# A delta rule woven into two MLPs: the attention's output computed transposed, in four column quadrants

## The chip, the cores and the metric

The kernel runs on one core of a Trainium2 chip. Its five engines run side by side and meet at semaphores: TensorE (PE; its weight loads are listed apart as PEld), VectorE (DVE), ScalarE (ACT), GpSimd (POOL) and SyncE (SP), whose queue issues the DMAs. The metric is the device time of one execution in microseconds (us). Before the change it is 1210.52 us, the median of three runs (1199.71 to 1212.69).

## What is computed

Inputs are q, k, v of 4 batches, 8 heads, 768 tokens and 48 features, and beta. The attention is a delta rule, token by token; its output is the input of a first MLP (ELU), and that of a second one (a sigmoid GELU), with 384 features and 2048 hidden units each:

```python
for t in range(S):
    y[:, :, t] = np.einsum('bhd,bhde->bhe', q[:, :, t], state)
    v_old = np.einsum('bhde,bhd->bhe', state, k_n[:, :, t])
    state = state + bt * np.einsum('bhd,bhe->bhde', k_n[:, :, t], v[:, :, t] - v_old)
x = y.transpose(0, 2, 1, 3).reshape(B * S, H * D)
h = x @ w_in;  g = elu(h);            x = g @ w_out      # first MLP
h = x @ w_in2; g = h * sig(1.702 * h); y = g @ w_out2    # second MLP
```

## The kernel before

The 768 tokens are taken in 6 blocks of 128. Within a block the recurrence is solved in closed form: the 128 tokens are four sub-blocks of 32 (SUBS, SUB), and `u`, the corrected values of a batch's 8 heads, comes out of a triangular solve. The MLPs run on the 512 tokens of a block (4 batches of 128) in 32 steps per block (STEPS): steps 0 to 15 are the 16 slices of 128 hidden units of the first MLP, 16 to 31 those of the second. A step has two products per slice, each of 9 matmuls of 128x128 by 512 columns (high and low parts of weights and data, in fp32r): `first_product` (h_ps, L834) and `second_product` (y_ps, L850). On TensorE step s issues the first product of step s+1 and the second product of step s-1, 18 large matmuls; `weave` puts the small matmuls of the attention of the next block between them. So block `it` carries the attention of block `it+1`; the attention of block 0 stands alone ahead of everything (the prologue), and block 5 carries none.

The attention's stages and their steps are a table, `make_schedule`. Steps 20 to 30 hold, per batch b, `chain(b)`: two `couple` stages, `solve`, three `sweep` stages, then `y` (L783, L786), `state` (L795) and `xT` (L805); the batches are skewed by one rank each and spread evenly over those steps. `PRODUCTS` says how many small matmuls a stage has, and so how `weave` spreads them and how `halves` splits a step's stages on ScalarE and VectorE, which handle some in the same step and hold the rest for the next one. A stage writes one of 3 PSUM banks (`slot`); the bank's former user must have been read out first (`take`).

- `solve` multiplies the inverse by the residual r_sb and ScalarE copies the result to u_sb, which lies in the memory of `lanes`. A `sweep` corrects rows of u_sb for up to three sub-blocks: its matmuls have 32 weight columns and write 32 PSUM rows each, in different column quadrants; VectorE subtracts.
- `y` computes a batch's output with tokens on the partitions: for each of 4 head pairs one matmul of q by the state (96 columns), and two of the masked q-k products by u (48 columns), added up in PSUM. ScalarE copies it to y_sb (L444). `xT` transposes it in three matmuls (L805); ScalarE and VectorE split that into x_hi (L450) and x_lo (L623), the data of the first MLP.

In block 0 the MLP weights arrive raw: SP loads w_raw (a ring of RAW_RING buffers, L285 and L286), ScalarE rounds it to the high part (`split_high`, L461), GpSimd subtracts for the low part (`split_low`, L383), and SP stores both in DRAM (L291), from where later blocks load them (L303). `split_high(s+2)` stands in ScalarE's step s behind the activation and the copy to g_hi, ahead of the attention's stages. SP's step s of block 0 is in this order:

```python
if s + AHEAD < STEPS:
    store_parts(s + AHEAD)            # waits for split_low(s + 2)
if s + RAW_RING < STEPS:
    sp.wait_ge(w_lo_ready, s + 1)
    load_weights(s + RAW_RING)
```

## Time and profile before

| | |
|---|---|
| runs | 1199.71, 1210.52, 1212.69 us |
| profiled execution | 1204.16 us, its span 1202.4 us |
| busy share of the span | PE 94%, PEld 77%, DVE 57%, ACT 37%, POOL 9% |
| chain that ended last | PE 81%, DVE 10%, issue 4%, ACT 3%, DMA 1% |
| large matmuls | L834 and L850, 1728 each |

The chain that ended last is followed back from the last instruction to whatever released each step of it; an engine's share of it is the share of the span in which nothing but that engine held the end up. In the timelines below a row is a run of like instructions: start in us from the span's start, duration, engine, line, operation, output<-inputs, shapes, count, and in brackets the idle time before it with what ended it. Each fp32 matmul of the attention stands in the trace as two records, one per pass.

### The profile page before, as it was taken

Reading aid. Unit: us, or ns where it says so; the run is one execution under the profiler, and the core shown is the slowest. Engines: PE = TensorE matmul, PEld = TensorE weight load, DVE = VectorE, ACT = ScalarE, POOL = GpSimd, SP = SyncE. Lnnn points to the kernel's source line nnn. Section 1 sums busy time; section 2 is a strip of 40 time slices with the busy share of each in tenths; the row PEclk is TensorE's granted clock in tenths of the full one; section 3 lists DMA queues with packets and bytes.
Section 4 is the critical chain, followed back from the end, with each engine's and each line's share of the span. In section 5 each row is a group of like instructions: output and inputs, shape, how many; then the busy total and the mean of one; then the engine's idle time right before and its main releaser. Section 6 shows DMA issues by size and latency. Waiting matters only on the chain.

```text
span 1202.4 us, 19180 instructions
## 1 busy us (share of the span) xinstructions
PE 1127.4 (94%) x6940; PEld 923.3 (77%) x6940; DVE 684.9 (57%) x1559; ACT 448.7 (37%) x674; POOL 114.0 (9%) x56
## 2 busy tenths in 40 slices
PE   5379988899999999999999989999999999999998
PEld 4278666788878788768878867878877878888887
DVE  5654589733569734367853367863366862344433
ACT  2322545533344432335342225442235452233422
POOL 5012243342000010000000000001000000000000
PEclk9589999999999999999999999999999999999999
DMA  5003666654866533656543476553375653367673
GB/s 158 1 1 85 230 199 219 205 181 132 238 184 193 162 94 105 135 196 185 170 132 97 112 218 169 158 168 99 103 211 158 184 149 104 104 172 210 182 203 114
DMA packets 79551, 183.97 MB, mean 153 GB/s; under 512 B 9056, under 2 KB 26464, under 8 KB 79456
## 3 DMA queue, kind: packets, MB, share of 16 engines
q1 hardware_dynamic: 79456, 182.68, 52.9%
q8 instruction: 62, 1.02, 0.4%
q14 instruction: 33, 0.27, 0.1%
HBM read 152.76 MB, written 29.88 MB: 152 GB/s over the span
## 4 chain that ended last, share of the span: by engine, by line
PE 81%; DVE 10%; issue 4%; ACT 3%; DMA 1%; POOL 0%; DVEq 0%; SPq 0%; ACTq 0%
PE h_ps L834 30%; PE y_ps L850 29%; PE slot L711 4%; PE slot L765 3%; PE slot L755 3%; PE slot L786 3%; PE slot L775 2%; DVE lanes L576 2%; DVE inv_lane L582 2%; PE slot L783 2%; PE slot L744 1%; PE slot L795 1%; DVE gq L542 1%; ACT tinv_t L431 1%; DVE g_sb L641 1%
## 5 line engine op out<-in xcount | busy, mean ns | idle before, releaser
L834 PE MATMUL h_ps<-x_hi,w_hl 128*128 128x512 f32 x1152 | 395.6, 419 | 15.4 <-POOL w_hl L383 12.1
L850 PE MATMUL y_ps<-g_hi,w_hl 128*128 128x512 f32 x1152 | 398.9, 414 | 0.0
L834 PEld LDWEIGHTS h_ps<-x_hi,w_hl 128*128 128x128 f32 x1152 | 208.3, 191 | 61.5 <-POOL w_hl L383 15.7
L850 PEld LDWEIGHTS y_ps<-g_hi,w_hl 128*128 128x128 f32 x1152 | 214.2, 190 | 39.5 <-issue 5.0
L850 PE MATMUL y_ps<-g_lo,w_hl 128*128 128x512 f32 x576 | 237.1, 412 | 0.0
L834 PE MATMUL h_ps<-x_lo,w_hl 128*128 128x512 f32 x576 | 235.4, 415 | 0.0
L475 ACT CAST g_hi<-g_sb 128x512 fp32r<-128x512 f32 x192 | 119.1, 620 | 277.0 <-DVE g_sb L641 169.1
L655 DVE TENSOR_TENSOR g_lo<-g_sb,g_hi 128x512 fp32r<-128x512 f32 x192 | 137.3, 715 | 85.2 <-ACT g_hi L475 84.7
L646 DVE TENSOR_TENSOR g_sb<-h_ps,e_sb 128x512 f32<-128x512 f32 x96 | 66.3, 690 | 146.5 <-ACT e_sb L470 146.2
L834 PEld LDWEIGHTS h_ps<-x_lo,w_hl 128*128 128x128 f32 x576 | 109.8, 191 | 18.9
L850 PEld LDWEIGHTS y_ps<-g_lo,w_hl 128*128 128x128 f32 x576 | 109.1, 189 | 18.6
L470 ACT ACTIVATE e_sb<-h_ps 128x512 f32<-128x512 f32 x96 | 57.5, 599 | 146.1 <-PE h_ps L834 145.8
L609 DVE TENSOR_TENSOR lanes<-lanes,slot 32x384 f32<-32x384 f32 x72 | 39.8, 553 | 103.6 <-PE slot L775 103.1
L468 ACT ACTIVATE e_sb<-h_ps 128x512 f32<-128x512 f32 x96 | 57.2, 596 | 83.3 <-PE h_ps L834 82.7
L542 DVE TENSOR_TENSOR gq<-slot,mask 128x512 f32<-128x512 f32 x96 | 61.7, 685 | 40.0 <-PE slot L711 40.0
L582 DVE TENSOR_TENSOR inv_lane<-inv_lane,lanes 128x120 f32<-128x120 f32 (+27 forms) x354 | 83.2, 276 | 0.2
L638 DVE TENSOR_SCALAR e_sb<-e_sb 128x512 f32<-128x512 f32 x96 | 40.5, 421 | 73.0 <-ACT e_sb L468 67.1
L755 PEld LDWEIGHTS slot<-tinv_t,gq 128*96 128x96 f32 x384 | 59.7, 171 | 27.7 <-issue 14.0
L576 DVE TENSOR_TENSOR lanes<-inv_lane,lanes 128x120 f32<-128x120 f32 (+27 forms) x354 | 77.5, 260 | 0.2
L765 PEld LDWEIGHTS slot<-r_sb,tinv_t 128*128 128x128 f32 x384 | 68.1, 190 | 9.1
L383 POOL TENSOR_TENSOR w_hl<-w_raw,w_hl 128x768 fp32r<-128x768 f32 x32 | 60.6, 1896 | 145.4 <-ACT w_hl L461 145.4
L786 PEld LDWEIGHTS slot<-lanes,gq 128*128 128x128 f32 x384 | 68.5, 190 | 7.3
(68 smaller groups left out, 1118.5 us busy)
## 6 DMA issues: line engine op xcount, KB each, us to landing
w_hl<-w_parts SPq DMA_DIRECT2D x320, 384.0 KB, 3.2
w_parts<-w_hl SPq DMA_DIRECT2D x32, 768.0 KB, 4.4
w_raw<-w_in SPq DMA_DIRECT2D x32, 192.0 KB, 4.4
w_raw<-w_out SPq DMA_DIRECT2D x32, 192.0 KB, 4.2
k_sb<-k_tok SPq DMA_DIRECT2D x6, 768.0 KB, 5.9
kq_t<-q_t SPq DMA_DIRECT2D x12, 384.0 KB, 7.2
v_sb<-v_tok SPq DMA_DIRECT2D x6, 768.0 KB, 8.0
y_out<-out_sb SPq DMA_DIRECT2D x18, 256.0 KB, 3.3
```

What stands on the lines that cost most here:

```text
L383: nc.gpsimd.tensor_tensor(w_hl[:, :, s % SPLIT_RING, 1, :], w_raw[:, s % RAW_RING, :].rearrange("p (m n) -> p m n", m=2), w_hl[:, :, s % S ...
L475: nc.scalar.copy(g_hi[:, g_buffer(s), :], g_sb[:]).then_inc(g_hi_ready, 1)
L542: nc.vector.tensor_tensor(gq[:, bass.DynSlice(4 * (i // 2) + i % 2, 2, step=2), :, :].rearrange("p h a t -> p h (a t)"), ps[:].rearrange(" ...
L576: multiplied.append(link(nc.vector.tensor_tensor(runs[n], inv_lane[:, js, k].unsqueeze(2).to_broadcast([P, width, below]), g_lane[:, k, k ...
L582: part_done[n] = link(nc.vector.tensor_tensor(rest, rest, runs[n], ALU.add))
L646: nc.vector.tensor_tensor(g_sb[:], h_ps[s % 2][:], e_sb[:], ALU.mult).then_inc(g_ready, 1)
L655: nc.vector.tensor_tensor(g_lo[:, g_buffer(s), :], g_sb[:], g_hi[:, g_buffer(s), :].bitcast(F32), ALU.subtract).then_inc(g_lo_ready, 1)
L755: last = nc.tensor.matmul(ps[0:P - SUB, a * P + SUB:(a + 1) * P], gq[:, 4 * i + a, 0, 0:P - SUB], tinv_t[:, 4 * i + a, SUB:], start=True, ...
L765: last = nc.tensor.matmul(ps[:, a * D:(a + n) * D], tinv_t[:, h, :], r_sb[:, h:h + n, :].rearrange("p h e -> p (h e)"), start=True, stop=True)
L786: last = nc.tensor.matmul(ps[:, o + D * half:o + D * half + D], gq[:, 2 * p + half, 1, :], u_sb[:, 2 * p + half, :], start=False, stop=hal ...
L834: last = nc.tensor.matmul(h_ps[s % 2][:], w_hl[:, 0, ring, w, c * P:(c + 1) * P], x[:, m, c, :], start=(c, n) == order[0], stop=(c, n) == ...
L850: last = nc.tensor.matmul(y_ps[c][:], w_hl[:, 1, ring, w, cols], g[:, g_buffer(s), :], start=f == 0 and n == 0, stop=f == FC - 1 and n == 2)
```

## The change

`y` and `xT` become one stage, `yT`, that computes the output with features on the partitions. Weights and data change sides: 32 columns of the state or of u are the weights, and q or the masked q-k products, 128 tokens wide, move. Four heads write the four column quadrants of one PSUM bank. Of a head's 48 features 32 go to the first two groups of 128 rows; the remaining 16 of two heads make up a quadrant of the third group, which takes three products per quadrant and not two, with zeros in u's padding. The rows of the first MLP's w_in are put in the new order on the host (`feature_rows`). A stage has 28 matmuls and they stand in one piece (no `yield`; PRODUCTS is 0). The copy to y_sb and the three transposes go. u_sb becomes a tile of its own with 64 columns per head, cleared once on VectorE, which also takes r_sb's place; the solve's matmuls take one head each, 48 columns. Against the memory this takes, RAW_RING goes from 4 to 3. A chain now has 8 ranks and not 9, so that the stages of steps 20 to 30 are spread anew.

```diff
-RAW_RING, SPLIT_RING = 4, 4
+RAW_RING, SPLIT_RING = 3, 4
-                + [("y", b), ("state", b), ("xT", b)])
+                + [("yT", b), ("state", b)])
...
-        u_sb = lanes[:, 0:HEADS * D].rearrange("p (h e) -> p h e", e=D)
-        r_sb = sb("r_sb", [P, HEADS, D])
+        u_sb = sb("u_sb", [P, HEADS, HALF])
+        u_pair = u_sb[:].rearrange("p (a h) e -> p a (h e)", h=2)
-        y_sb = r_sb[:].rearrange("p (b h) e -> p b (h e)", b=B)
...
-                if stage == "y":
-                    ps = filled(act, "y", i, it)
-                    nc.scalar.copy(y_sb[:, i, :], ps[:, 0:HD]).then_inc(slot_read_act, 1)
-                if stage == "xT":
-                    ps = filled(act, "xT", i, it)
+                if stage == "yT":
+                    ps = filled(act, "yT", i, it)
...
             nc.vector.memset(zero[:], 0.0).then_inc(consts_dve, 1)
+            nc.vector.memset(u_sb[:], 0.0).then_inc(consts_dve, 1)
...
                     for a in range(H):
                         h = i * H + a
-                        n = min(2, H - a)
-                        last = nc.tensor.matmul(ps[:, a * D:(a + n) * D], tinv_t[:, h, :],
-                                                r_sb[:, h:h + n, :].rearrange("p h e -> p (h e)"), start=True, stop=True)
+                        last = nc.tensor.matmul(ps[:, a * D:(a + 1) * D], tinv_t[:, h, :], u_sb[:, h, 0:D],
+                                                start=True, stop=True)
...
-                if stage == "y":
-
-                    for a in range(PAIRS_B):
-                        p, o = PAIRS_B * i + a, a * 2 * D
-                        nc.tensor.matmul(ps[:, o:o + 2 * D], kq_t[:, p, 1, :], state[:, p, :], start=True, stop=False)
-                        yield
-                        for half in range(2):
-                            last = nc.tensor.matmul(ps[:, o + D * half:o + D * half + D], gq[:, 2 * p + half, 1, :],
-                                                    u_sb[:, 2 * p + half, :], start=False, stop=half == 1)
-                            if half == 1 and a == PAIRS_B - 1:
-                                last.then_inc(slot_filled, 1)
-                            yield
+                if stage == "yT":
+
+                    for c in range(DC):
+                        cols = slice(c * P, (c + 1) * P)
+                        for operand in range(2 if c < DC - 1 else 3):
+                            for quad in range(SUBS):
+                                out = ps[SUB * quad:SUB * quad + SUB, cols]
+                                if c < DC - 1:
+                                    h = i * H + SUBS * c + quad
+                                    p, e = h // 2, h % 2 * (D - SUB)
+                                    lhs = (state[:, p, h % 2 * D + e:h % 2 * D + e + SUB], u_sb[:, h, e:e + SUB])[operand]
+                                else:
+                                    p = i * PAIRS_B + quad
+                                    h = 2 * p + (operand == 2)
+                                    lhs = (state[:, p, SUB:2 * SUB], u_pair[:, p, SUB:2 * SUB],
+                                           u_pair[:, p, D:D + SUB])[operand]
+                                rhs = kq_t[:, p, 1, :] if operand == 0 else gq[:, h, 1, :]
+                                last = nc.tensor.matmul(out, lhs, rhs, start=operand == 0,
+                                                        stop=operand == (1 if c < DC - 1 else 2))
+                    last.then_inc(slot_filled, 1)
...
-                if stage == "xT":
-
-                    for c in range(DC):
-                        last = nc.tensor.transpose(ps[:, c * P:(c + 1) * P], y_sb[:, i, c * P:(c + 1) * P], ident[:])
```

How the rows of TensorE move is seen in the middle of the loop over blocks, in the first step that makes an output. Before, this is step 25, here from the last third of `y` of batch 0 to the sweep behind it:

```order
L786 MATMUL slot<-lanes,gq 128x48
L850 MATMUL y_ps<-g_hi,w_hl 128x512
L786 MATMUL slot<-lanes,gq 128x48
L850 MATMUL y_ps<-g_hi,w_hl 128x512
L783 MATMUL slot<-state,kq_t 128x96
L850 MATMUL y_ps<-g_lo,w_hl 128x512
L786 MATMUL slot<-lanes,gq 128x48
L850 MATMUL y_ps<-g_hi,w_hl 128x512
L786 MATMUL slot<-lanes,gq 128x48
L850 MATMUL y_ps<-g_hi,w_hl 128x512
L246 REGISTER_ALU
L775 MATMUL slot<-lanes,gq 32x48 x24
```

In the changed kernel it is step 26 (lines are about 9 higher: L842 and L858 are the large products, L783 the sweep, L804 the new stage):

```order
L842 MATMUL h_ps<-x_hi,w_hl 128x512
L257 REGISTER_ALU x2
L804 MATMUL slot<-kq_t,state 32x128 x4
L804 MATMUL slot<-gq,u_sb 32x128 x4
L804 MATMUL slot<-kq_t,state 32x128 x4
L804 MATMUL slot<-gq,u_sb 32x128 x4
L804 MATMUL slot<-kq_t,state 32x128 x4
L804 MATMUL slot<-gq,u_sb 32x128 x8
L257 REGISTER_ALU
L783 MATMUL slot<-u_sb,gq 32x48 x24
L842 MATMUL h_ps<-x_hi,w_hl 128x512
```

The small products of the output no longer stand one by one between large ones; they stand in one piece, directly ahead of the sweep.

On the SP queue the second place is the program's start. Before, these are the DMAs from the last two raw loads ahead of block 0 to the first one inside it (k_sb are the next keys, w_parts the stores of split weights, kq_t, beta and v_sb the next block's inputs):

```order
L285 DMA w_raw<-w_in 128x384
L286 DMA w_raw<-w_out 128x384
L285 DMA w_raw<-w_in 128x384
L286 DMA w_raw<-w_out 128x384
L270 DMA k_sb<-k_tok 128x1536
L291 DMA w_parts<-w_hl 256x1x768 x2
...
L291 DMA w_parts<-w_hl 256x1x768
L285 DMA w_raw<-w_in 128x384
L286 DMA w_raw<-w_out 128x384
```

In the changed kernel the same stretch reads:

```order
L296 DMA w_raw<-w_in 128x384
L297 DMA w_raw<-w_out 128x384
L281 DMA k_sb<-k_tok 128x1536
L302 DMA w_parts<-w_hl 256x1x768 x2
...
L302 DMA w_parts<-w_hl 256x1x768
L296 DMA w_raw<-w_in 128x384
L297 DMA w_raw<-w_out 128x384
```

One load fewer stands ahead of block 0 (weights 0 to 2 and not 0 to 3). Inside it the rows are the same, a store and then a load per step, but the load behind the store of weights 2 is now that of weights 3 and not 4, and so on.

## Rows read from the trace of the kernel before

**Rows 1.** Busy time by stretch, blocks 0 and 3: us, PE, PEld, DVE, ACT, POOL.

```profile
114.90:316.90 202.00, 186.47 (x1131) 149.34 (x1131) 127.35 (x256) 92.78 (x137) 65.17 (x32) 0.97 0.63 195
693.30:881.80 188.50, 182.86 (x1150) 149.56 (x1149) 110.61 (x260) 70.63 (x107) 8.18 (x2) 1.00 0.54 152
```

**Rows 2.** Timeline of PE: starts of two steps without attention.

```profile
752.37 0.62 PE L834 MATMUL h_ps<-x_hi,w_hl 128*128 128x512 f32 x2
...
756.45 0.39 PE L834 MATMUL h_ps<-x_hi,w_hl 128*128 128x512 f32 x1
```

**Rows 3.** Timeline of PE in step 25 of block 3: y products and a sweep.

```profile
840.03 0.48 PE L850 MATMUL y_ps<-g_hi,w_hl 128*128 128x512 f32 x1
840.35 0.31 PE L786 MATMUL slot<-lanes,gq 128*128 128x48 f32 x2
840.48 0.47 PE L850 MATMUL y_ps<-g_hi,w_hl 128*128 128x512 f32 x1
840.80 0.35 PE L783 MATMUL slot<-state,kq_t 128*128 128x96 f32 x2
840.93 0.48 PE L850 MATMUL y_ps<-g_lo,w_hl 128*128 128x512 f32 x1
...
841.84 0.48 PE L850 MATMUL y_ps<-g_hi,w_hl 128*128 128x512 f32 x1
842.25 0.88 PE L775 MATMUL slot<-lanes,gq 96*32 96x48 f32 x48
843.06 0.50 PE L850 MATMUL y_ps<-g_lo,w_hl 128*128 128x512 f32 x1
```

**Rows 4.** Timeline of PE: a sweep with two quadrants, then transposes.

```profile
851.88 0.87 PE L775 MATMUL slot<-lanes,gq 96*32 96x48 f32 x32
852.68 0.51 PE L834 MATMUL h_ps<-x_hi,w_hl 128*128 128x512 f32 x1
...
853.05 0.48 PE L834 MATMUL h_ps<-x_hi,w_hl 128*128 128x512 f32 x1
```

**Rows 5.** Groups of instructions of DVE: line, out<-in, count, busy us, mean ns.

```profile
L674 DVE MEMSET tinv_t<- 128x4096 f32 x1 | 3.5, 3472 | 0.8 <-issue 0.8
```

**Rows 6.** Timeline of PE in the prologue: first y stage, sweep, first large product.

```profile
92.42 0.43 PE L783 MATMUL slot<-state,kq_t 128*128 128x96 f32 x2
...
95.20 0.88 PE L775 MATMUL slot<-lanes,gq 96*32 96x48 f32 x48
...
112.53 0.70 PE L834 MATMUL h_ps<-x_hi,w_hl 128*128 128x512 f32 x2 [0.66 <-ACT x_hi L450]
```

**Rows 7.** Timeline of SP's DMA issues in block 0.

```profile
194.26 0.52 SPq L291 DMA_DIRECT2D w_parts<-w_hl  x1
...
195.47 0.97 SPq L286 DMA_DIRECT2D w_raw<-w_out  x1
```

**Rows 8.** Timeline of POOL in block 0: the low halves of weights 2, 14, 16.

```profile
118.12 1.81 POOL L383 TENSOR_TENSOR w_hl<-w_raw,w_hl 128x768 fp32r<-128x768 f32 x1 [23.72 <-ACT w_hl L461]
...
192.23 2.00 POOL L383 TENSOR_TENSOR w_hl<-w_raw,w_hl 128x768 fp32r<-128x768 f32 x1 [2.86 <-ACT w_hl L461]
...
202.22 1.87 POOL L383 TENSOR_TENSOR w_hl<-w_raw,w_hl 128x768 fp32r<-128x768 f32 x1 [3.14 <-ACT w_hl L461]
```

**Rows 9.** Timeline of ACT in block 0: the high half of weights 16.

```profile
201.30 0.84 ACT L461 CAST w_hl<-w_raw 128x768 fp32r<-128x768 f32 x1 [0.18 <-DMA w_raw<-w_out]
```

**Rows 10.** Line L286, raw loads in block 0 (28 of them).

```profile
DMA to landing us min/median/max: 3.5/4.2/5.8
```

**Rows 11.** Groups of instructions of POOL in block 0.

```profile
L383 POOL TENSOR_TENSOR w_hl<-w_raw,w_hl 128x768 fp32r<-128x768 f32 x30 | 57.0, 1901 | 145.4 <-ACT w_hl L461 145.4
```

**Rows 12.** DMA issues of the page: count, KB each, us to landing.

```profile
w_hl<-w_parts SPq DMA_DIRECT2D x320, 384.0 KB, 3.2
```

**Rows 13.** Timeline of PE: a wait for split weights in block 0.

```profile
155.80 0.74 PE L834 MATMUL h_ps<-x_hi,w_hl 128*128 128x512 f32 x2 [2.97 <-POOL w_hl L383]
```

**Rows 14.** Busy time of a stretch behind that wait; granted clock after POOL's count.

```profile
156.90:160.40 3.50, 3.50 (x10) 2.76 (x9) 3.50 (x4) 1.95 (x3) 1.66 (x1) 0.51 1.00 308
```

More of the change, by code:

```diff
@@ L32 @@
 CREDIT = 1
-CONSTS_POOL, CONSTS_DVE = 9, 4
+CONSTS_POOL, CONSTS_DVE = 9, 5
 BANKS = 3
@@ L97 @@
 STAGES = [x for s in range(STEPS) for x in SCHEDULE[s]]
-EMPTIED_BY = {"kT": "act", "gram": "dve", "resid": "dve", "couple": "act", "solve": "act", "y": "act",
-              "state": "dve", "xT": "dve", "sweep": "dve"}
+EMPTIED_BY = {"kT": "act", "gram": "dve", "resid": "dve", "couple": "act", "solve": "act", "yT": "dve",
+              "state": "dve", "sweep": "dve"}
 SLOTS = [x for x in STAGES if x[0] in EMPTIED_BY]
@@ L106 @@
 PRODUCTS = {"sourc": 0, "clear": 0, "lanes": 0, "place": 0, "colum": 0, "inver": 0, "kT": 4, "gram": 0.5,
-            "resid": PAIRS_B, "coupl": 4, "solve": H, "sweep": 1, "y": 3 * PAIRS_B, "state": PAIRS_B, "xT": DC}
+            "resid": PAIRS_B, "coupl": 4, "solve": H, "sweep": 1, "yT": 0, "state": PAIRS_B}
 def products_of(stages):
@@ L131, in halves, with feature_rows @@
     return stages[:n], stages[n:]
+def feature_rows():
+    rows = []
+    for c in range(DC - 1):
+        for quad in range(SUBS):
+            h = SUBS * c + quad
+            rows += [h * D + h % 2 * (D - SUB) + n for n in range(SUB)]
+    for p in range(PAIRS_B):
+        rows += [2 * p * D + SUB + n for n in range(D - SUB)] + [(2 * p + 1) * D + n for n in range(D - SUB)]
+    return rows
 def g_buffer(s):
@@ L439, in attention @@
                     ps = filled(act, "solve", i, it)
[L440 removed]
+                    nc.scalar.copy(u_sb[:, i * H:(i + 1) * H, 0:D],
                                    ps[:, 0:HD].rearrange("p (h e) -> p h e", e=D)).then_inc(slot_read_act, 1)
[L442 to L446 removed]
+                if stage == "yT":
+                    ps = filled(act, "yT", i, it)
                     if not isinstance(it, int):
@@ L600, in attention @@
                     dve.wait_ge(v_in, it * 16 + 16)
-                    nc.vector.tensor_tensor(r_sb[:, heads, :], v_sb[:, heads, :],
+                    nc.vector.tensor_tensor(u_sb[:, heads, 0:D], v_sb[:, heads, :],
                                             ps[:, 0:HD].rearrange("p (h e) -> p h e", e=D),
@@ L608, in attention @@
                         rows, own = slice(SUB * r, SUB * r + SUB), slice(b * H, (b + 1) * H)
-                        last = nc.vector.tensor_tensor(u_sb[rows, own, :], u_sb[rows, own, :],
+                        last = nc.vector.tensor_tensor(u_sb[rows, own, 0:D], u_sb[rows, own, 0:D],
                                                        ps[rows, 0:HD].rearrange("p (h e) -> p h e", e=D), ALU.subtract)
@@ L723, in attention @@
                           "sweep": [("solve", i)] * (i < B) + [("sweep", i - 1)] * (i > 0),
-                          "y": [("sweep", i + SUBS - 2)], "state": [], "xT": [("y", i)]}[stage]
+                          "yT": [("sweep", i + SUBS - 2)], "state": []}[stage]
                 if stage == "gram":
@@ L775, in attention @@
                             last = nc.tensor.matmul(ps[rows, a * D:(a + 1) * D], gq[0:P - SUB, h, 0, rows],
-                                                    u_sb[0:P - SUB, h, :], start=True, stop=True)
+                                                    u_sb[0:P - SUB, h, 0:D], start=True, stop=True)
                     last.then_inc(slot_filled, 1)
                     yield
-                if stage == "y":
-                    for a in range(PAIRS_B):
-                        p, o = PAIRS_B * i + a, a * 2 * D
-                        nc.tensor.matmul(ps[:, o:o + 2 * D], kq_t[:, p, 1, :], state[:, p, :], start=True, stop=False)
-                        yield
-                        for half in range(2):
-                            last = nc.tensor.matmul(ps[:, o + D * half:o + D * half + D], gq[:, 2 * p + half, 1, :],
-                                                    u_sb[:, 2 * p + half, :], start=False, stop=half == 1)
-                            if half == 1 and a == PAIRS_B - 1:
-                                last.then_inc(slot_filled, 1)
-                            yield
+                if stage == "yT":
+                    for c in range(DC):
+                        cols = slice(c * P, (c + 1) * P)
+                        for operand in range(2 if c < DC - 1 else 3):
+                            for quad in range(SUBS):
+                                out = ps[SUB * quad:SUB * quad + SUB, cols]
[12 more added lines that the diff above has]
+                    last.then_inc(slot_filled, 1)
@@ L796, in attention @@
                                                 kn[:, 2 * p:2 * p + 2, :].rearrange("p h d -> p (h d)")[:, 0:HALF + D],
-                                                u_sb[:, 2 * p:2 * p + 2, :].rearrange("p h e -> p (h e)"),
-                                                start=True, stop=True)
+                                                u_sb[:, 2 * p:2 * p + 2, 0:D], start=True, stop=True)
                         if a == PAIRS_B - 1:
-                            last.then_inc(slot_filled, 1)
-                        yield
-                if stage == "xT":
-                    for c in range(DC):
-                        last = nc.tensor.transpose(ps[:, c * P:(c + 1) * P], y_sb[:, i, c * P:(c + 1) * P], ident[:])
-                        if c == DC - 1:
                             last.then_inc(slot_filled, 1)
@@ L829, in first_product @@
                     if s == 0 and (c, n) == (0, 2):
-                        emptied(pe, "xT", B - 1, it)
+                        emptied(pe, "yT", B - 1, it)
                     if s == FC and n != 1:
@@ L942 @@
         "w_in": np.ascontiguousarray(
-            np.stack([moe_w_in, moe2_w_in]).reshape(2, DC, P, FC, P).transpose(0, 3, 2, 1, 4)).reshape(STEPS, P, HD),
+            np.stack([moe_w_in[feature_rows()], moe2_w_in]).reshape(2, DC, P, FC, P).transpose(0, 3, 2, 1, 4)).reshape(STEPS, P, HD),
         "w_out": np.stack([moe_w_out, moe2_w_out]).reshape(STEPS, P, HD),
```

3 lines of the change are left out of this document (1 added, 2 removed).

## The prediction

> **What bounds the kernel now.** The reading began with the busy time by stretch of the trace, one stretch per block of tokens [rows 1], because the change does different things in different blocks. Blocks 1 to 4 are TensorE's: it is busy for 182.9 of the 188.5 us of block 3. In the timeline of a step that carries no attention, 18 large products take 756.45 - 752.37 = 4.08 us, 0.227 us each, with no gap [rows 2]. Every attention product woven in adds its own time, so what leaves TensorE in blocks 1 to 4 shortens them one for one. Block 0 is longer, 202.0 us from its first activation to that of block 1, with TensorE idle for 15.5 us of it [rows 1]: there the MLP weights come in raw and are split by ScalarE and GpSimd. So the second reading was that path, queue by queue, and the change touches it too: RAW_RING goes from 4 to 3.
>
> **What leaves TensorE and what comes.** From one large product to the next with one y product between them it is 840.93 - 840.48 = 0.45 us [rows 3], 0.22 more than the bare 0.227. A y stage has 12 such products: 2.7 us. A transpose between two large ones makes it 853.05 - 852.68 = 0.37 us [rows 4], 0.14 more; three of them are 0.4, of which the first here still follows a sweep, so I take 0.35. Together a batch's output costs 3.05 us.
>
> The new stage is 28 products of 32 weight columns and 128 moving columns, each in two passes as all fp32 products here (48 records for a sweep's 24 products [rows 3]). Four go to the four column quadrants, so it is 14 rounds. The trace has no such product, but the sweep is built alike with 48 columns: three quadrants, 16 rounds, 843.06 - 842.25 = 0.81 us [rows 3]; and with two quadrants, 32 records, 852.68 - 851.88 = 0.80 us [rows 4]. The time goes by rounds and not by products: quadrants run beside each other. A round of 128 columns lies between 0.051 us (0.81/16, all fixed cost) and 0.135 us (all in proportion to columns). Since the end of the sweep is counted in the 0.81, I take 0.112, so 14 x 0.112 = 1.6 us, and 0.3 us for entry and exit: before the sweep the step from the large product is 842.25 - 841.84 = 0.41 us [rows 3] in place of 0.227, and something like it stands behind. The stage is 1.9 us (0.9 to 2.3). The Trainium skill ("TensorE: Matmul & The Clock Gate", Part 3, measured speedup against the span model) has four packed products gain 3.07 times and three columns 2.38 times, not fully. By it the 56 passes of 0.112 us would take 6.3/3.07 = 2.05 us plus the 0.3, an estimate, and the total below would be some 7 us higher; this trace's three quadrants lose nothing against two, so I stay with the row.
>
> The gain is 3.05 - 1.9 = 1.15 us per batch, 16 batches in blocks 1 to 4: 18 us, and 1 more for the three places per block where the new stage stands directly ahead of a sweep and shares its entry: **-19 us** (-12 to -35). The solve's products now move 48 columns instead of 96, but a 48-column product (gq, 840.03 to 840.48) and a 96-column one (state, 840.48 to 840.93) woven between large ones cost the same 0.45 us [rows 3], so nothing. ScalarE loses 24 copies; it waits for others nearly everywhere, so nothing. The new memset of u_sb is half as large as that of tinv_t, 3.5 us [rows 5], and lies on VectorE at the program's start, ahead of its wait for the first keys; uncovered it would cost 1.7 us once. New waits: the new stage needs the sweep two ranks below it emptied; in the weave that sweep is issued a step earlier, some 18 large products (4 us) ahead of the new stage, and VectorE has that time for the sweep's three subtractions, so no wait.
>
> In the prologue nothing hides the attention. One y stage lasts 95.20 - 92.42 = 2.78 us there [rows 6] and the new one 1.9; the transposes and the copy ahead of them go as well, but the first new stage exposes the wait for VectorE's sweep more, since x_lo now stands ahead of it on VectorE. Replayed with these durations, the first large product starts near 107.5 instead of 112.53 [rows 6]: **-5 us** (-3 to -6).
>
> **The ring of raw weights.** In block 0 the SP queue does, per step, the store of split weights n (it waits until GpSimd has finished split n), and right behind it the raw load: of n+2 with four buffers, of n+1 with three. With four, two loads are under way for one split. With three, load n+1 starts only when split n is done, and split n+1 needs that load: one closed loop per step. Its parts: from the end of GpSimd's split (192.23 + 2.00 = 194.23 [rows 8]) to the issue of the second half of the load at 195.47 [rows 7] 1.24 us; its landing, 4.2 us in the median, 3.5 to 5.8 [rows 10]; ScalarE's half 0.84 [rows 9] and 0.08 to GpSimd; GpSimd's half 1.90 in the mean [rows 11]. That is 8.3 us. The loop can be seen whole once: split 14 ends at 194.23, the load issued then lets ScalarE start at 201.30 [rows 9], and GpSimd ends split 16 at 202.22 + 1.87 = 204.09 [rows 8]: 9.9 us, with the slowest landing. I take 8.5, the median and a few slow landings. Block 0's steps now take 202.0/32 = 6.3 us, so the loop becomes the bound. TensorE's work of a step fits under it (4.08 us bare); ScalarE's stages of attention queue behind its wait for the load, and TensorE's later stages behind those, which moves work inside the loop's period but does not lengthen it.
>
> Block 0 then is: 118.12 + 1.81 - 114.9 = 5.0 us to the end of split 2 [rows 1, 8], 29 rounds of 8.5 us for splits 3 to 31 = 246.5, and the tail, two first halves and one second half of 9 large products (3 x 2.04), four state products (0.9) and about 1 us by which TensorE lags: 8. Together 259.5 in place of 202.0: **+57.5 us**. What the lighter stages save inside block 0 is hidden under the loop. Lower bound: the 384 KB loads of split weights land in 3.2 us [rows 12]; with that the loop is 7.3 and the sum 225, +23. Upper: every landing at 5.8 gives 9.9 and +98; I go to 9.1, +75, since most landings stand at the median.
>
> **Sum.** The profiled execution took 1204.2 us: 1204.2 - 19 - 5 + 57.5 = **1237 us**. The median of the runs shown, 1210.5, lies 0.5% above that execution, and the lowest, 1199.7, as much below, so I leave the sum where it is.
>
> **Rivals.**
> - *The load is hidden anyway (faster).* If the loop stays under block 0's own step, 6.3 us, nothing is added and the time is 1204 - 24 = 1180, a little less with block 0's own four batches. For it: with four buffers even the slowest load kept ScalarE waiting for 0.18 us only [rows 9]. Against: that slack is the second load in flight, which goes. The landing would have to be 6.3 - (1.24 + 0.84 + 0.08 + 1.90) = 2.2 us, and the shortest one here is 3.5 [rows 10]. The sum turns to a gain where a round is under 7.3 us.
> - *The loop closes but is shorter (no change).* Landings of 3.2 to 3.5 with less traffic about make 7.3 to 7.6 us a round, +23 to +31, and 1203 to 1211 in all.
> - *The fourth quadrant does not run beside the other three.* The sweeps use quadrants 1 to 3 alone. At three and one the stage has 28 rounds: 3.4 us, +24 over 16 batches: 1261. All in a row, 6.6 us, would be over 1300.
> - *The clock falls.* TensorE stood idle for 2.97 us until 155.80 [rows 13], and just behind that the granted clock is 0.51 (the lower level, 1.2 GHz) for a stretch of 3.5 us [rows 14]. In the light steps of the new block 0 it would idle about 4 us each time. A light step at half clock is 8.2 us, still under 8.5, so most of it is hidden; where half the rounds pay 1.75 us (half of such a stretch) it is +25: 1262.
>
> **How the numbers follow.** The forecast (loop of 8.1 to 9.1 us, quadrants side by side: 1225 to 1255) gets 0.66; the quadrants 0.08; the clock 0.08; the shorter loop 0.10; the hidden load 0.08. The range leaves out the hidden load and the far ends of the others: 1207 to 1266. A measurement of this kernel can tell about 1% from no change, 12 us: faster 0.08, same 0.10, slower 0.82.
>
> **What would show it.** In the profile after, in block 0, the spacing of GpSimd's splits should stand near 8.3 to 8.5 us nearly throughout, ScalarE should wait for the DMA of w_raw before each of its halves (some 3 us or more each time), and TensorE for GpSimd's w_hl. Block 0 should last about 260 us, blocks 1 to 4 each about 4.7 us less than now, and the new stage should take 1.9 us between its large neighbours, its records in groups of four. The first large product should start near 107.5. The prediction is wrong if splits follow each other at 6.3 us (the load is hidden), or if blocks 1 to 4 grow (the quadrants do not overlap).

## The result and the profile after

The changed kernel takes **1232.34 us** (median of four runs, 1225.36 to 1238.71) against 1206.33 us for the kernel before on the same chip: ratio 1.0239, 95% interval 1.0193 to 1.0285. It is slower by 2.4% (1.9 to 2.9). The forecast was 1237, so the questions are whether the 57 us of the ring and the 24 us of the lighter stages are really what was added up, and whether they can be had apart.

The busy time by stretch, one stretch per block from its first activation to the next one's (columns as in [rows 1]: stretch, us, PE, PEld, DVE, ACT, POOL with their instruction counts, then PE's granted clock, DMA share, GB/s). After the change:

```profile
111.90:374.00 262.10, 206.15 (x1248) 161.24 (x1248) 117.51 (x257) 91.34 (x134) 62.80 (x32) 0.86 0.48 151
374.00:558.60 184.60, 180.17 (x1265) 146.02 (x1264) 110.55 (x260) 68.94 (x103) 8.18 (x2) 0.98 0.55 156
558.60:738.00 179.40, 177.33 (x1265) 143.82 (x1265) 108.28 (x260) 68.91 (x103) 8.21 (x2) 1.00 0.57 159
738.00:917.40 179.40, 177.33 (x1265) 143.81 (x1265) 108.29 (x260) 68.89 (x103) 8.18 (x2) 1.00 0.56 159
917.40:1096.60 179.20, 177.15 (x1265) 143.99 (x1265) 104.61 (x256) 69.03 (x103) 0.00 (x0) 1.00 0.56 155
```

And of before, the three blocks that [rows 1] leaves out:

```profile
316.90:503.10 186.20, 184.13 (x1150) 150.82 (x1149) 108.18 (x260) 70.74 (x107) 8.18 (x2) 0.99 0.55 154
503.10:693.30 190.20, 184.43 (x1150) 150.41 (x1149) 110.50 (x260) 70.72 (x107) 8.17 (x2) 0.99 0.54 150
...
881.80:1066.40 184.60, 182.55 (x1150) 149.65 (x1149) 104.92 (x256) 70.75 (x107) 0.00 (x0) 1.00 0.54 150
```

The spans differ by 1232.6 - 1202.4 = 30.2 us. Block 0 begins at 111.9 instead of 114.9 (-3.0) and lasts 262.1 instead of 202.0 (+60.1); blocks 1 to 4 last 722.6 together instead of 749.5 (-26.9); block 5 is unchanged at 136. The whole loss lies in block 0, and every other part gained.

What block 0 waits for stands in its waits (engine, line, what it waited for from whom: us in all, times, longest):

```profile
POOL w_hl L394 <- ACT w_hl L469: 205.8, 30, 18.7
ACT w_hl L469 <- DMA w_raw<-w_out: 87.2, 25, 6.4
...
PE h_ps L842 <- POOL w_hl L394: 38.7, 14, 5.4
```

ScalarE now waits for the raw load before 25 of its 30 halves, 3.5 us in the mean, GpSimd waits for ScalarE, and TensorE for GpSimd. With four buffers the only such wait inside block 0 was 0.18 us [rows 9]. One round of the loop, on POOL, on SP's queue and on ACT (start, duration, idle time ahead of it and what ended that):

```profile
185.24 1.80 POOL L394 TENSOR_TENSOR w_hl<-w_raw,w_hl 128x768 fp32r<-128x768 f32 x1 [6.38 <-ACT w_hl L469]
193.44 1.80 POOL L394 TENSOR_TENSOR w_hl<-w_raw,w_hl 128x768 fp32r<-128x768 f32 x1 [6.40 <-ACT w_hl L469]
195.20 2.93 POOL L386 TENSOR_TENSOR sq<-k_sb 128x1536 f32<-128x1536 f32 x1
201.64 1.80 POOL L394 TENSOR_TENSOR w_hl<-w_raw,w_hl 128x768 fp32r<-128x768 f32 x1 [3.52 <-ACT w_hl L469]
```

```profile
187.07 0.52 SPq L302 DMA_DIRECT2D w_parts<-w_hl  x1
187.63 0.61 SPq L296 DMA_DIRECT2D w_raw<-w_in  x1
188.28 0.97 SPq L297 DMA_DIRECT2D w_raw<-w_out  x1
```

```profile
192.53 0.83 ACT L469 CAST w_hl<-w_raw 128x768 fp32r<-128x768 f32 x1 [3.82 <-DMA w_raw<-w_out]
```

The split ends at 185.24 + 1.80 = 187.04. SP issues the store at 187.07 and only then the load, whose second half goes out at 188.28 (1.24 us after the split) and is what ACT waits for until 192.53 (4.25); ACT's half takes 0.83, the step to POOL 0.08, POOL's half 1.80. The sum is 8.20 us, and the next rows follow at 193.44 - 185.24 = 8.20 and 8.20 again. GpSimd's extra work at 195.20 lies inside the wait and delays nothing.

The chain of work that ended last, by engine, had 81% PE and 1% DMA before; now it runs through this loop:

```profile
PE 70%; DMA 8%; DVE 8%; issue 4%; ACT 4%; POOL 3%; SPq 2%; DVEq 0%; ACTq 0%; POOLq 0%
```

The new stage, in the timeline of PE where a sweep follows it and where a large product does (as [rows 3]; 28 products in two passes are 56 records):

```profile
702.84 0.40 PE L842 MATMUL h_ps<-x_hi,w_hl 128*128 128x512 f32 x1
703.16 0.43 PE L804 MATMUL slot<-kq_t,state 128*32 128x128 f32 x8
703.41 0.40 PE L804 MATMUL slot<-gq,u_sb 128*32 128x128 f32 x8
703.62 0.40 PE L804 MATMUL slot<-kq_t,state 128*32 128x128 f32 x8
...
704.72 0.86 PE L783 MATMUL slot<-u_sb,gq 96*32 96x48 f32 x48
...
729.02 0.43 PE L804 MATMUL slot<-kq_t,state 128*32 128x128 f32 x8
...
730.69 0.73 PE L842 MATMUL h_ps<-x_hi,w_hl 128*128 128x512 f32 x2
```

Eight records, two passes in each of four quadrants, take 703.62 - 703.41 = 0.21 to 0.22 us, so a round of four is 0.109 us and the 14 rounds 1.5. From the stage's first record to the sweep it is 704.72 - 703.16 = 1.56 us, to a large product 730.69 - 729.02 = 1.67. Ahead of it the large product holds TensorE for 703.16 - 702.84 = 0.32 instead of the bare 0.227 [rows 2]: 0.09 for the entry. The stage costs 1.65 us ahead of a sweep and 1.76 ahead of a large product.

### The profile page after: what moved, and what is told of

Its sections match the earlier page's. It is cut to its first block, busy times and chain, and to the rows that moved or that the text cites. A ratio compares the mean times of both kernels' runs of the same rounds, so it can differ in the third digit from the quotient of the medians.

```text
span 1232.6 us, 20504 instructions
## 1 busy us (share of the span) xinstructions
PE 1120.7 (91%) x7636; PEld 907.2 (74%) x7636; DVE 673.9 (55%) x1560; ACT 438.3 (36%) x650; POOL 111.6 (9%) x56
## 4 chain that ended last, share of the span: by engine, by line
PE 70%; DMA 8%; DVE 8%; issue 4%; ACT 4%; POOL 3%; SPq 2%; DVEq 0%; ACTq 0%; POOLq 0%
PE h_ps L842 27%; PE y_ps L858 27%; DMA w_raw<-w_out 8%; PE slot L720 4%; POOL w_hl L394 3%; PE slot L804 3%; PE slot L773 2%; PE slot L764 2%; PE slot L783 2%; ACT w_hl L469 2%; DVE lanes L585 1%; SPq L296 1%; PE slot L753 1%; PE slot L811 1%; DVE inv_lane L591 1%
## 5 line engine op out<-in xcount | busy, mean ns | idle before, releaser
L842 PE MATMUL h_ps<-x_hi,w_hl 128*128 128x512 f32 x1152 | 395.1, 423 | 40.6 <-POOL w_hl L394 38.7
L858 PE MATMUL y_ps<-g_hi,w_hl 128*128 128x512 f32 x1152 | 384.1, 409 | 0.2 <-DVE g_lo L664 0.2
L842 PEld LDWEIGHTS h_ps<-x_hi,w_hl 128*128 128x128 f32 x1152 | 212.7, 196 | 91.2 <-POOL w_hl L394 44.2
L858 PEld LDWEIGHTS y_ps<-g_hi,w_hl 128*128 128x128 f32 x1152 | 214.9, 193 | 42.3 <-issue 5.0
L842 PE MATMUL h_ps<-x_lo,w_hl 128*128 128x512 f32 x576 | 238.2, 420 | 0.0
L858 PE MATMUL y_ps<-g_lo,w_hl 128*128 128x512 f32 x576 | 234.8, 408 | 0.0
L842 PEld LDWEIGHTS h_ps<-x_lo,w_hl 128*128 128x128 f32 x576 | 113.0, 196 | 20.5
L858 PEld LDWEIGHTS y_ps<-g_lo,w_hl 128*128 128x128 f32 x576 | 110.2, 191 | 20.3
L647 DVE TENSOR_SCALAR e_sb<-e_sb 128x512 f32<-128x512 f32 x96 | 46.9, 489 | 108.9 <-ACT e_sb L476 104.0
L551 DVE TENSOR_TENSOR gq<-slot,mask 128x512 f32<-128x512 f32 x96 | 61.7, 684 | 48.6 <-PE slot L720 48.6
L773 PEld LDWEIGHTS slot<-u_sb,tinv_t 128*128 128x128 f32 x384 | 71.0, 198 | 11.8
L720 PE MATMUL slot<-kq_t 64*128 64x256 f32 x384 | 60.2, 436 | 15.7 <-DVE gq L551 9.6
L764 PE MATMUL slot<-tinv_t,gq 128*96 128x96 f32 x384 | 62.6, 260 | 11.5 <-ACT tinv_t L442 11.5
L585 DVE TENSOR_TENSOR lanes<-inv_lane,lanes 128x120 f32<-128x120 f32 (+27 forms) x354 | 72.9, 246 | 0.2
L591 DVE TENSOR_TENSOR inv_lane<-inv_lane,lanes 128x120 f32<-128x120 f32 (+27 forms) x354 | 72.1, 244 | 0.2
```

The costliest lines, as they stand in the source:

```text
L551: nc.vector.tensor_tensor(gq[:, bass.DynSlice(4 * (i // 2) + i % 2, 2, step=2), :, :].rearrange("p h a t -> p h (a t)"), ps[:].rearrange(" ...
L585: multiplied.append(link(nc.vector.tensor_tensor(runs[n], inv_lane[:, js, k].unsqueeze(2).to_broadcast([P, width, below]), g_lane[:, k, k ...
L591: part_done[n] = link(nc.vector.tensor_tensor(rest, rest, runs[n], ALU.add))
L720: last = nc.tensor.matmul(banks[half][:, a * 2 * P:(a + 1) * 2 * P], kq_t[rows, p, 0, :], kq_t[rows, p, :, :].rearrange("p a t -> p (a t)" ...
L764: last = nc.tensor.matmul(ps[0:P - SUB, a * P + SUB:(a + 1) * P], gq[:, 4 * i + a, 0, 0:P - SUB], tinv_t[:, 4 * i + a, SUB:], start=True, ...
L773: last = nc.tensor.matmul(ps[:, a * D:(a + 1) * D], tinv_t[:, h, :], u_sb[:, h, 0:D], start=True, stop=True)
```

## The experiments

Two theories were open. **The loop on SP's queue**: the loss is the closed round (split, store, load, split), which comes of three buffers together with the place of the load in SP's order. **The clock**: block 0 is long because TensorE, idle in each round, runs at the lower level; the granted clock of block 0 fell from 0.97 [rows 1] to 0.86. The granted clock is a mean over the two levels, 2.4 GHz (1.0) and 1.2 GHz (0.5, as in [rows 14]), so 0.86 means 28% of 262 us at half speed, 73 us, against 6% of 202, 12 us. A third question was whether the lighter stage gained by the quadrants, as counted, or by its place. Four of the kernels ran beside the kernel before at 1203.92 us, the other three (three buffers with the early load, TensorE kept busy, the stage woven again) beside it at 1208.08 on another chip; ratios are each against its own.

**The old attention with three buffers.** On the kernel before, one number changes:

```diff
-RAW_RING, SPLIT_RING = 4, 4
+RAW_RING, SPLIT_RING = 3, 4
```

> The kernel before with RAW_RING 3 and nothing else. Theory (closed loop): block 0 goes from 202 to 255-265 us with splits 8.3 to 8.6 us apart, blocks 1 to 4 stay, the whole 1258 to 1266 us. Rival (the new output stage and its order make block 0 long): within 5 us of before.

It takes 1259.76 us, ratio 1.0491 [1.0421, 1.0561]. The waits of block 0, in the same view as above:

```profile
ACT w_hl L461 <- DMA w_raw<-w_out: 92.6, 24, 6.8
```

And its block 0, in the columns of [rows 1]:

```profile
113.80:377.50 263.70, 203.42 (x1132) 159.30 (x1131) 115.39 (x257) 93.23 (x137) 62.82 (x32) 0.92 0.48 151
```

Block 0 lasts 263.7 us, splits follow each other at 8.57 us in the mean, and in the quiet rounds the rows of GpSimd stand at the same 8.2 us as in the changed kernel. So the ring alone makes the loss: 263.7 - 202.0 = 61.7 us in block 0. The attention inside the round hardly matters to its length (263.7 us with the old stages, 262.1 with the new one), and neither does the clock: here it is 0.92 and not 0.86, and block 0 is no shorter.

**The load ahead of the next step's store.** On the changed kernel, ring 3, SP's step is turned round: the load of s+3, which needs only split s, goes ahead of the store of s+2:

```diff
-                        if s + AHEAD < STEPS:
-                            store_parts(s + AHEAD)
                         if s + RAW_RING < STEPS:
                             sp.wait_ge(w_lo_ready, s + 1)
                             load_weights(s + RAW_RING)
+                        if s + AHEAD < STEPS:
+                            store_parts(s + AHEAD)
```

> The changed kernel with one edit: in SP's step s of block 0 the raw load of weights s+3 stands ahead of the store of split weights s+2, so it waits only for split s (whose buffer it takes) and not behind the store's wait for split s+2. Three buffers, as in the changed kernel, but a load is again under way beside a split. Theory (closed loop of load and split): rounds of GpSimd's splits fall from 8.5 to about 6 us, block 0 from 262 to about 197 us (202 of before less some 5 for its own lighter output stages), the whole to about 1170 us. Rival (block 0 is long because of the new stage in one piece and the half clock, or because three buffers are too few in themselves): 1220 to 1235 us.

The kernel takes **1176.24 us** (1172.51 to 1180.71), ratio 0.9774 [0.971, 0.9837]: faster than both kernels. Blocks 0 and 3 by stretch, and PE's and ACT's largest waits on the weights in block 0:

```profile
113.00:314.80 201.80, 183.34 (x1248) 145.43 (x1248) 128.70 (x257) 91.22 (x134) 65.30 (x32) 0.96 0.63 197
678.00:858.90 180.90, 178.84 (x1265) 145.02 (x1264) 108.22 (x260) 68.89 (x103) 8.45 (x2) 0.99 0.56 158
```

```profile
PE h_ps L842 <- POOL w_hl L394: 12.0, 9, 3.7
...
ACT w_hl L469 <- DMA w_raw<-w_out: 2.5, 1, 2.5
```

Block 0 is back at the 201.8 us it had with four buffers [rows 1], ScalarE waits for one load and not 25, and TensorE's wait for split weights falls from 38.7 to 12.0 us. The load is no faster here (landing again 4.2 us in the median); it is merely issued a split earlier. It still stands behind a store in SP's queue, but now that of weights s+1 and not s+2, so it goes out when split s+1 is done; two loads are then under way for one split, as four buffers gave before. Nothing else was changed, so the 56 us between the two versions are the order on SP's queue. The granted clock came back with it, to 0.96: its fall in the changed kernel followed from the waits. One part of the expectation did not come: block 0 was to gain about 5 us from its own lighter stages (197 us, the whole 1170), and it is as long as before. TensorE's busy time there fell by 3.1 us (186.5 to 183.3) and its idle time rose by 2.9; what takes up the saving is not settled.

**The same order on the kernel before, ring 3.** This tells what three buffers cost when the loop is open:

```diff
-RAW_RING, SPLIT_RING = 4, 4
+RAW_RING, SPLIT_RING = 3, 4
...
-                        if s + AHEAD < STEPS:
-                            store_parts(s + AHEAD)
                         if s + RAW_RING < STEPS:
                             sp.wait_ge(w_lo_ready, s + 1)
                             load_weights(s + RAW_RING)
+                        if s + AHEAD < STEPS:
+                            store_parts(s + AHEAD)
```

> The kernel before with three raw buffers and the raw load ahead of the store on SP. Theory (two loads under way are enough, and the order on SP, not the number of buffers, closed the loop): as the kernel before, 1200 to 1208 us; and the kernel with the new output stage and the early load is 25 to 28 us below this one, which is the worth of the new stage alone. Rival (a third buffer of slack was worth something by itself): 1212 or more.

1206.94 us over ten runs (1197.84 to 1218.07), ratio 1.0009 [0.9967, 1.0052]: the fourth buffer is worth nothing that could be measured once the load is issued early. With it the four corners are known:

| | loop open | loop closed |
|---|---|---|
| old output stages | 1203.9 to 1208.1 (four buffers), 1206.9 (three) | 1259.8 |
| new output stage | 1176.2 | 1232.3 |

The new stage is worth 27.5 us with the loop closed and 28 to 31 with it open (25 to 28 were expected; the 31 sets runs of two chips against each other), and the loop 53 to 56 us in either row. The two parts add up; neither hides the other.

**The load ahead of the store, but as late.** The same order as in the faster version, but the load waits for split s+2, as the store does. The loop stays closed; only the store is taken out of it:

```diff
-                            sp.wait_ge(w_lo_ready, s + 1)
+                            sp.wait_ge(w_lo_ready, s + AHEAD + 1)
```

> The changed kernel with the raw load of s+3 ahead of the store of s+2 on SP, but still waiting for split s+2: the loop stays closed, its round loses the issue of the store (0.6 us) and whatever of the 4.2 us landing comes from sharing the DMA engines with the 768 KB store. Theory: each us off the round is worth 29 us. If only the issue goes: rounds of 7.9, block 0 245, about 1216 us. If the landing falls to 3.2 too, as that of the 384 KB loads of later blocks: rounds of 6.9, block 0 215, about 1187 us.

1183.33 us, ratio 0.9832 [0.9776, 0.9888]. Where the loop alone binds, in the timelines of POOL and SP:

```profile
188.92 1.80 POOL L394 TENSOR_TENSOR w_hl<-w_raw,w_hl 128x768 fp32r<-128x768 f32 x1 [5.50 <-ACT w_hl L469]
194.60 1.83 POOL L394 TENSOR_TENSOR w_hl<-w_raw,w_hl 128x768 fp32r<-128x768 f32 x1 [3.88 <-ACT w_hl L469]
```

```profile
190.75 0.33 SPq L296 DMA_DIRECT2D w_raw<-w_in  x1
191.12 0.43 SPq L297 DMA_DIRECT2D w_raw<-w_out  x1
```

The landing of the second halves of the raw loads in block 0:

```profile
DMA to landing us min/median/max: 2.5/2.5/4.2
```

Such a quiet round is 194.60 - 188.92 = 5.68 us and no longer 8.20. The issue of the second half comes 191.12 - 190.72 = 0.40 us after the split instead of 1.24, and the load lands in 2.5 us instead of 4.2. So of the loop's 8.2 us, 2.5 are the store that stood ahead of the load: 0.84 for its place in the issue, 1.7 in the landing. The landing is not a fixed latency of the load; most of its excess over 2.5 us is the 768 KB store ahead of it on the queue. The Trainium skill ("DMA: Bandwidth & Descriptors", Queues, rings and completion order) says that each DMA engine consumes a queue's descriptors in ring order, and this pair of landings, 2.5 and 4.2 us, agrees. The loop binds only in part of this kernel's rounds: ScalarE waits for the load before 19 of its halves, the 29 rounds are 6.76 us in the mean, and block 0 lasts 212.9 us. The lower of the two expectations (rounds of 6.9, block 0 215, 1187 us) is met in the sum, by quiet rounds that are shorter than it had them and others that something else holds up.

**TensorE kept busy in block 0.** On the changed kernel, matmuls whose results nobody reads are put at the end of steps 6 to 14, 17 and 18 of block 0 and ahead of two of its sweeps:

```diff
+                        if isinstance(it, int) and it == 0 and (6 <= s <= 14 or s in (17, 18)):
+                            emptied(pe, "gram", PAIRS - 1, 1)
+                            fill(slot[0], 8)
```

> The changed kernel (loop closed) with matmuls that compute nothing wanted, put where TensorE would stand idle in block 0: 8 of 256 columns at the end of steps 6 to 14, 17 and 18, and 6 ahead of the sweeps 0 and 2 of that block. In the changed kernel the clock stood at its lower level for 75 us of the stretch 100 to 400, and rounds 4, 7, 25 and 28 were late by 0.7 to 2.0 us because ScalarE was late. Theory (the closed loop alone sets block 0, the clock is hidden under it): the half-clock time falls by more than half and block 0 stays at 258 to 262 us, the whole 1228 to 1234. Rival (the lower clock is a sizeable part of the loss): block 0 falls by 10 us or more, the whole below 1222.

1254.59 us, ratio 1.0422 [1.0321, 1.0524]. Blocks 0 and 1 by stretch:

```profile
109.50:376.10 266.60, 230.98 (x1448) 186.27 (x1448) 116.80 (x257) 91.28 (x134) 62.91 (x32) 0.94 0.48 149
376.10:562.40 186.30, 181.69 (x1266) 146.90 (x1265) 110.87 (x260) 69.04 (x104) 8.18 (x2) 0.97 0.55 153
```

And a stretch of block 0 where the fillers stand:

```profile
163.00:190.00 27.00, 27.00 (x122) 22.94 (x121) 13.85 (x48) 7.82 (x12) 5.59 (x4) 0.99 0.45 144
```

The granted clock of block 0 rises from 0.86 to 0.94, by the reckoning above from 73 to 32 us at half speed, and block 0 does not shrink: 266.6 us against 262.1. With half the slow time gone, a theory that lays a sizeable part of the 60 us on the clock should have seen it. In the stretch from 163 to 190 us TensorE is busy throughout at clock 0.99, and GpSimd's splits still start 8.19 to 8.21 us apart, as in the quiet rounds of the changed kernel: the round does not go by the clock. The total lies outside both expectations. What this kernel loses beyond block 0, in blocks 1 and 2 (186.3 and 187.8 against 184.6 and 179.4) and as much in block 3, lies partly in idle times of TensorE in their first steps, put down to VectorE's gq (2.1 to 2.8 us a block) and to "issue" (3.8 us in block 2, 2.0 in block 3), and partly in a lower granted clock (0.97 to 0.98). What makes these is not settled. The experiment speaks against the clock as the cause of block 0's length; its total says nothing more.

**The stage's loops exchanged.** On the faster version, all products of one quadrant stand in a row, and the quadrants follow each other; the products and their number are the same:

```diff
-                        for operand in range(2 if c < DC - 1 else 3):
-                            for quad in range(SUBS):
+                        for quad in range(SUBS):
+                            for operand in range(2 if c < DC - 1 else 3):
```

> The kernel with the early load, and the loops of the new stage exchanged: all products of one quadrant one after another, then the next quadrant. If products run beside each other only while neighbours in the program lie in different quadrants, the stage takes most of 56 passes of 0.109 us, 5 to 6 us in place of 1.6, and the whole some 65 us more than the kernel with the early load. If TensorE reaches ahead past products of the same quadrant, the stage stays at 1.6 us and the time is that of the early load.

1189.29 us in a single run, 13 more than the version it is made from. In the timeline of PE:

```profile
649.36 0.45 PE L804 MATMUL slot<-kq_t,state 128*32 128x128 f32 x8
649.61 0.42 PE L804 MATMUL slot<-gq,u_sb 128*32 128x128 f32 x8
...
651.44 0.27 PE L804 MATMUL slot<-gq,u_sb 128*32 128x128 f32 x1
...
651.55 0.27 PE L804 MATMUL slot<-gq,u_sb 128*32 128x128 f32 x1
651.66 0.85 PE L783 MATMUL slot<-u_sb,gq 96*32 96x48 f32 x40
```

From first to last record it is 651.55 - 649.36 = 2.19 us instead of 1.46. A stage run one quadrant after the other would take 56 x 0.109 = 6.1 us, so neither expectation holds: the first records still come as eight of the state and then eight of u, though the program has the state and u of one quadrant next to each other. TensorE started matmuls of other quadrants ahead of waiting ones of the same quadrant. In the stage's later part it runs out of other quadrants, and at the end the records of u follow each other 0.11 us apart (651.44, 651.55). The extra 0.73 us in the 24 stages of the program is 17.5 us; 13 were measured. Blocks 0 to 4, with 20 of the stages, are 13.9 us longer in all for 14.6 counted, and the first block begins 1.8 us earlier in this execution. So rounds of four in 0.109 us are four quadrants side by side, in the time in which the last quadrant, alone at the end, takes one pass (0.11 us), and the order of the loops is what lets all of the stage have it.

**The stage woven again.** On the faster version the stage yields after each group of four products, so that large products stand between its 7 groups. PRODUCTS tells `weave` and `halves` of them, so the split of a step's stages on ScalarE and VectorE is made anew too:

```diff
-            "resid": PAIRS_B, "coupl": 4, "solve": H, "sweep": 1, "yT": 0, "state": PAIRS_B}
+            "resid": PAIRS_B, "coupl": 4, "solve": H, "sweep": 1, "yT": 7, "state": PAIRS_B}
...
-                    last.then_inc(slot_filled, 1)
+                            if (c, operand) == (DC - 1, 2):
+                                last.then_inc(slot_filled, 1)
+                            yield
```

> The kernel with the early load, but the new stage given back to the weave: its 7 groups of four products stand singly between large products. If each entry into 32-column products and each exit from them costs as at the sweep (0.1 us before the group over the 0.227, 0.2 behind it), a stage costs 7 x (0.22 + 0.3) = 3.6 us in place of 1.8, and 20 stages make the whole some 35 us longer, about 1211 us, no better than the old stage. If entry and exit are hidden beside the large products, the time stays at 1176.

1225.55 us in a single run, 49 more. Blocks 2 to 4 last 188.2 to 188.4 us instead of 180.7 to 180.9: 7.5 us for four stages, 1.9 us each; TensorE's busy time in block 2 is 186.3 us instead of 178.7, so this is its own time and not a wait. In the timeline of PE:

```profile
681.78 0.73 PE L860 MATMUL y_ps<-g_hi,w_hl 128*128 128x512 f32 x2
682.45 0.43 PE L804 MATMUL slot<-gq,u_sb 128*32 128x128 f32 x8
682.80 0.50 PE L860 MATMUL y_ps<-g_lo,w_hl 128*128 128x512 f32 x1
```

From the group's start to the next large product it is 0.35 us for 0.22 us of products, and ahead of it 0.67 us pass for two large ones that take 2 x 0.227 bare: about 0.34 us per group that is not its products. Seven groups then pay 2.4 us where the stage in one piece pays 0.09 + 0.14 once (1.76 less 14 rounds of 0.109), 2.2 us more per stage; measured is 1.9. By this 20 stages are 38 us of the 49; the first block is 13.5 us longer, more than its four stages, and why is not settled. The `yield` left out was part of the gain: woven like the stages it replaced, the new stage costs more than they did (blocks of 188.2 us, against 184.6 in block 4 of the kernel before).

## Why the prediction was right, step by step

- **The closed loop** carried the forecast and is shown: three buffers alone make it, and the order on SP's queue alone takes it away. Term by term: split to issue 1.24 (predicted 1.24), landing 4.25 (4.2), ScalarE 0.83 (0.84), step to GpSimd 0.08 (0.08), GpSimd 1.80 (1.90); 8.2 in the quiet rounds against 8.3. From the end of split 2 at 115.27 + 1.82 to that of split 31 at 363.33 + 1.81 the 29 rounds take 248.05 us, 8.55 each (predicted 8.5).

```profile
115.27 1.82 POOL L394 TENSOR_TENSOR w_hl<-w_raw,w_hl 128x768 fp32r<-128x768 f32 x1 [18.71 <-ACT w_hl L469]
...
311.97 1.82 POOL L394 TENSOR_TENSOR w_hl<-w_raw,w_hl 128x768 fp32r<-128x768 f32 x1 [8.38 <-ACT w_hl L469]
...
363.33 1.81 POOL L394 TENSOR_TENSOR w_hl<-w_raw,w_hl 128x768 fp32r<-128x768 f32 x1 [7.29 <-ACT w_hl L469]
```

- **"Work inside the loop's period does not lengthen it"** held for most rounds, but not for four, and there the term was a little small: ScalarE came late for reasons other than the load. The split that starts at 311.97 came 10.2 us after the one before, because ScalarE was free but its buffer of split weights was not: the second products of an earlier step had not yet read it.

```profile
311.06 0.83 ACT L469 CAST w_hl<-w_raw 128x768 fp32r<-128x768 f32 x1 [4.31 <-PE y_ps L858]
```

  The four (2.0, 1.2, 1.1 and 0.7 us) sum to 5.0 us: in two of them the buffer was not free, in one ScalarE was still at work for the attention, and in one it was held by the activation, whose inputs came late from TensorE and VectorE. Rounds with a slow landing add about as much, and so 8.2 becomes 8.55. Block 0 is then 5.2 + 248.0 + 8.9 = 262.1 us, against 5.0 + 246.5 + 8 predicted: +60.1 for +57.5.
- **The new stage** was put at 1.9 us and is 1.65 to 1.76. The round was put at 0.112 us from the sweeps' 0.81 us and is 0.109; the entry and exit, put at 0.3, are 0.09 and 0.03 to 0.14. The quadrants run fully beside each other. The Trainium skill ("TensorE: Matmul & The Clock Gate", Part 3, measured speedup against the span model) has 3.07 times for four products packed by rows, with 512 moving columns; these, packed by columns, differ from it: 56 passes in 14 rounds of the single pass's 0.109 us are 4.0 times, and the total is not 7 us higher for it.
- **The gain of blocks 1 to 4** was put at -19 and is -26.9. The shortest blocks compare as 184.6 and 179.2 (block 4, before and after), -5.4 per block or -22 for four: the stage's 0.15 to 0.25 us above. The other 5 us seem not to be the change's: blocks 1 to 3 of the profiled execution of before were 11.1 us longer in all than three like its block 4, those of after 5.8 us. In before, blocks 2 and 3 have 3.9 and 3.8 us of TensorE's idle time in their first steps (VectorE's gq 2.4 and 2.6, "issue" 1.5 and 1.2), and blocks 1 and 2 a clock of 0.99; in after, block 1 has 2.6 us of such idle time and a clock of 0.98. Which blocks are hit differs from one profiled kernel to the next, and what makes it is not settled. The sum of the forecast took one such execution as its base, which is where this part of the difference comes from.
- **The prologue** was put at -5: the first large product starts at 109.50 instead of 112.53, -3.0, and not at 107.5. From the first couple stage to that product it is 109.50 - 77.33 = 32.2 us against 37.2 before, the predicted -5.0; but everything ahead of the couple stage was 2 us later in this execution, and that start lies between 73.0 and 78.6 over the executions profiled here. The old stages took 35.8 us for that stretch in the run with three buffers, so -5.0 is one pair of executions, and -3.6 another.

```profile
77.33 3.85 PE L764 MATMUL slot<-tinv_t,gq 128*96 128x96 f32 x24 [3.38 <-ACT tinv_t L442]
...
109.50 1.17 PE L842 MATMUL h_ps<-x_hi,w_hl 128*128 128x512 f32 x4
```

- **The memset of u_sb** takes 1.76 us on VectorE ahead of the keys and is hidden: VectorE still waits 1.78 us for them behind it.

```profile
1.89 1.76 DVE L517 MEMSET u_sb<- 128x2048 f32 x1 [0.38 <-issue]
5.44 1.76 DVE L680 TENSOR_TENSOR sq<-k_sb 128x1536 f32<-128x1536 f32 x1 [1.78 <-DMA k_sb<-k_tok]
```

- **The rivals.** The hidden load would have asked for rounds under 6.3 us, the shorter loop for 7.3 to 7.6; the quiet rounds are 8.2, and but for one of 7.9 the others are longer. The fourth quadrant runs beside the others. The clock did fall, as that rival had it (0.86 in block 0), but the quiet rounds are 8.2 us at either clock, and taking half of the slow time away did not shorten the block.

So the sum came out through 60.1 - 57.5 = +2.6 in block 0, -8 in the later blocks and +2 in the prologue: 3 us under the forecast in the profiled execution, 5 in the median. The errors are small by themselves, and partly they cancel; that the total came within 5 us is to that extent luck, while the loop, which decided between faster and slower, was read term by term.

## What to carry to other kernels

Count a buffer ring by what is in flight per consumer step, not by its depth: here a load that stood in the queue behind the store of the split just ahead of its own closed a loop of issue, landing and both halves of the work, and its round was a sum of rows that could be read beforehand; behind the store of one split earlier it left the loop open. Ask the queue's order before asking memory for another buffer: two lines exchanged on SP's queue gave back all that the missing buffer cost, and turned a kernel slower by 2.4% into one faster by 2.3%. Small products in column quadrants did best here in one piece and ordered with the quadrant innermost; woven between full-width products each group paid its entry and exit again.

## What was not expected of the hardware

- TensorE started matmuls of other quadrants ahead of ones that stood earlier in the program and waited for their own quadrant; with the loops exchanged the stage took 2.19 us from first to last record, where 56 passes one after another would be 6.1. At its end a sweep's first records even start among the last ones of the stage.
- A group of 32-column products between full-width ones costs about 0.34 us over its own time, entry and exit together, in the rows shown (1.9 us a stage for seven groups instead of one).
- A 192 KB load lands in 2.5 us where nothing stands ahead of it on its queue and in 4.2 us behind a 768 KB store. Its issue is shorter too: 0.43 us for the second half instead of 0.97.
- With the same matmuls in it, blocks 1 to 4 of one kernel differ by up to 5.6 us (184.6 to 190.2 in the kernel before), through idle times of TensorE in a block's first steps, which the trace puts down to VectorE and to "issue", and through stretches at the lower clock. They are as large as the gain of the new stage in a block, so a block should be read against the shortest of its like.
